# Attention inside a fused kernel: gates turned per token, the gate product on VectorE, TensorE's products regrouped

## What was changed

Tanh is taken of the gates as they come in, by token, into a padded tile; four whole 128 x 128 transposes turn it, into the upper halves of the two PSUM banks that hold the attention output, and ScalarE scales it out of there. VectorE multiplies the attention output by the gate straight out of PSUM, so the ScalarE copy is gone; the product of q and carry moves from VectorE to GpSimd. On TensorE `front` is split into `bias` and `scores`, and each tile's order becomes bias, ranks, head columns, gate turn, scores, attend, increments. VectorE works one tile behind instead of two. GpSimd's constants come before the first mask, the scatter before the masks, and the loads have another order; the routing weights are loaded by ScalarE's queue.

```diff
-        gate_rows = sb("gate_rows_scale", [P, 1], F32, ga)
-        gate_half = sb("gate_half", [P, 2], F32, ga)
-        gate = [sb(f"gate{i}", [P, HH * P], F32, ga) for i in range(4)]
-        oT = [sb(f"oT{i}", [P, 2, 2 * P], F32, ga) for i in range(2)]
+        og_pad = [sb(f"og_pad{i}", [P, HH, 2, 64], F32, ga) for i in range(NG)]
+        gate = [sb(f"gate{i}", [P, 2, 2 * P], F32, ga) for i in range(2)]
...
-        BIAS, SCORES, OUT_T, OUT, STATE = bank[0:2], bank[2:4], psum[:, 4:6], bank[6], bank[7]
+        BIAS, SCORES, OUT, STATE = bank[0:2], bank[2:4], bank[6], bank[7]
+        OUT_T, GATE = psum[:, 4:6, 0:2 * P], psum[:, 4:6, 2 * P:4 * P]
...
+                wait(sp, update_ready, n - B + 1)
                 sp.dma_start(kv_tok[b][:], tok[i * P:(i + 1) * P, :]).then_inc(tok_in[b], 16)
 
             def gate_load(n):
                 c, b = divmod(n, B)
                 i = b * NC + c
-                wait(sp, og_ready, n - B + 1)
-                sp.dma_start(og_tok[b][:, 0:DM], o_tok[i * P:(i + 1) * P, :]).then_inc(og_in[b], 16)
+                wait(sp, tanh_ready, n - B + 1)
+                sp.dma_start(og_tok[b][:], o_tok[i * P:(i + 1) * P, :]).then_inc(og_in[b], 16)
...
-            sp.wait_ge(pads_made, 1)
+            loads(0)
             gate_load(0)
-            loads(0)
-            gate_load(1)
-            gate_load(2)
-            loads(1)
             rows_store(0)
             group_rows(0)
-            for n in range(B):
+            query_rows(0)
+            loads(1)
+            gate_load(1)
+            for n in range(1, B):
                 query_rows(n)
             loads(2)
+            gate_load(2)
+            rows_store(1)
             loads(3)
-            rows_store(1)
-            for n in range(3, 6):
-                gate_load(n)
             group_rows(1)
-            sp.wait_ge(head_out_made, 1)
-            for o in range(2):
-                for g, w in ((0, wg), (E, wog)):
-                    for r in range(2):
-                        sp.dma_start(head_out[64 * o:64 * o + D, 2 * r:2 * r + 2, o, D1 + g:D1 + g + E],
-                                     w.rearrange("(j o r d) e -> o r d j e", j=2, o=2, r=2)[o, r]).then_inc(route_in, 16)
+            gate_load(3)
             sp.dma_start(rms_gain[:, 0:DM], rms_g.partition_broadcast(P)).then_inc(gain_in, 16)
             sp.dma_start(rms_gain[:, DM:], rms_g[DM - TAIL:DM].partition_broadcast(P)).then_inc(gain_in, 16)
             for n in range(B, NT):
                 carry_rows(n)
                 loads(n)
                 query_rows(n)
-                if n + 2 < NT:
-                    gate_load(n + 2)
+                gate_load(n)
...
-            def gated_heads(n):
-                pool.wait_ge(oT_copied, n + 1)
-                pool.wait_ge(gate_ready, n + 1)
-                wait(pool, head_ready, n - 1)
-                q = slice(0, M2)
-                pool.tensor_tensor(zT[n % 2][q].rearrange("p s t -> p (s t)"), oT[n % 2][q].rearrange("p r t -> p (r t)"),
-                                   gate[n % 4][q], ALU.mult).then_inc(z_ready, 1)
+            def carried(n):
+                c, b = divmod(n, B)
+                pool.wait_ge(qk_in[b], 32 * c + 32)
+                pool.wait_ge(carry_in[b], 32 * c)
+                wait(pool, chunk_done, n - 1)
+                q = slice(0, 64 + D)
+                pool.tensor_tensor(qa[n % 2][q].rearrange("p a t -> p (a t)"), qk_sb[b][q, 0].rearrange("p a t -> p (a t)"),
+                                   carry[b][q].rearrange("p a t -> p (a t)"), ALU.mult).then_inc(qa_ready, 1)
...
+            constants()
             mask(0, 0)
             weigh(0)
             mask(0, 1)
-            constants()
...
-            for i in range(NT + 1):
-                if i >= 1:
-                    gated_heads(i - 1)
+            for i in range(NT):
+                if B <= i + 1 < NT:
+                    carried(i + 1)
                 if B <= i < NT - B:
                     fade(i)
+                if 2 * B <= i < NT - B:
+                    scatter(i - 2 * B)
                 if i + 1 < NT:
                     mask(i + 1, 0)
                 if i + 1 < NT - B:
                     weigh(i + 1)
                 if i + 1 < NT:
                     mask(i + 1, 1)
-                if 2 * B <= i < NT - B:
-                    scatter(i - 2 * B)
-                elif i in (NT - B, NT - B + 1):
...
             def gates(n):
+                b = n % B
+                if n < NG:
+                    act.wait_ge(pads_made, n + 1)
+                act.wait_ge(og_in[b], 16 * (n // B) + 16)
+                wait(act, og_ready, n - NG + 1)
+                nc.scalar.activation(og_pad[n % NG][:, :, :, 0:D].rearrange("p (r j) o d -> p j o r d", r=2),
+                                     og_tok[b][:].rearrange("p (j o r d) -> p j o r d", j=2, o=2, r=2), ACT.Tanh, scale=0.5).then_inc(tanh_ready, 1)
+
+            def route_loads():
+                act.wait_ge(head_out_made, 1)
+                for o in range(2):
+                    for g, w in ((0, wg), (E, wog)):
+                        for r in range(2):
+                            act.dma_start(head_out[64 * o:64 * o + D, 2 * r:2 * r + 2, o, D1 + g:D1 + g + E],
+                                          w.rearrange("(j o r d) e -> o r d j e", j=2, o=2, r=2)[o, r]).then_inc(route_in, 16)
+
+            def gate_copy(n):
                 act.wait_ge(og_ready, n + 1)
-                wait(act, z_ready, n - 3)
-                t = gate[n % 4][0:M2]
-                nc.scalar.activation(t, BIAS[1][0:M2], ACT.Tanh, scale=gate_rows[0:M2, 0:1]).then_inc(tanh_ready, 1)
-                act.wait_ge(tanh_ready, n + 1)
-                nc.scalar.activation(t, t, ACT.Copy, bias=0.5, scale=0.5).then_inc(gate_ready, 1)
+                wait(act, z_ready, n - 1)
+                nc.scalar.activation(gate[n % 2][0:M2], GATE[0:M2], ACT.Copy, bias=0.5, scale=0.5).then_inc(gate_ready, 1)
 
             def gate_exp(g):
...
-            def outputs(n):
-                act.wait_ge(chunk_done, n + 1)
-                wait(act, z_ready, n - 1)
-                nc.scalar.activation(oT[n % 2][0:M2], OUT_T[0:M2, :, 0:2 * P], ACT.Copy).then_inc(oT_copied, 1)
...
-                    outputs(i - 1)
                 if i % B == 2 and i >= B:
                     gate_exp(i // B - 1)
                 if i % B == 1 and i // B + 2 < NC:
@@ -861,10 +851,11 @@
                 if i + 1 < NT:
                     weights(i + 1, 0)
                     weights(i + 1, 1)
-                if i + 3 < NT:
-                    gates(i + 3)
-                if i >= 3:
-                    double_tail(i - 3)
+                    gate_copy(i + 1)
+                if i + 2 < NT:
+                    gates(i + 2)
+                if i >= 2:
+                    double_tail(i - 2)
...
-            def carried(n):
-                c, b = divmod(n, B)
-                dve.wait_ge(qk_in[b], 32 * c + 32)
-                dve.wait_ge(carry_in[b], 32 * c)
-                wait(dve, chunk_done, n - 1)
-                q = slice(0, 64 + D)
-                dve.tensor_tensor(qa[n % 2][q].rearrange("p a t -> p (a t)"), qk_sb[b][q, 0].rearrange("p a t -> p (a t)"),
-                                  carry[b][q].rearrange("p a t -> p (a t)"), ALU.mult).then_inc(qa_ready, 1)
+            def gated_heads(n):
+                dve.wait_ge(chunk_done, n + 1)
+                dve.wait_ge(gate_ready, n + 1)
+                wait(dve, head_ready, n - 1)
+                q = slice(0, M2)
+                dve.tensor_tensor(zT[n % 2][q].rearrange("p (r j) t -> p r (j t)", r=2), OUT_T[q], gate[n % 2][q], ALU.mult).then_inc(z_ready, 1)
...
-            for i in range(NT + 2):
-                if i >= 2:
-                    floor(i - 2)
-                if B <= i + 1 < NT:
-                    carried(i + 1)
-                if i >= 2:
-                    invert(i - 2)
-                    scaled(i - 2)
-                if i + 1 < NT:
-                    probs(i + 1, 0)
-                if i >= 2:
-                    head_sum(i - 2)
+            for i in range(NT + 1):
                 c = i // B
-                ranked = i % B == 2 and c >= 1
-                if ranked:
-                    dve.wait_ge(ranks_made, c)
-                if i < NT - B:
-                    update(i)
-                if ranked:
-                    rank_read(c - 1)
-                if i + 1 < NT:
-                    probs(i + 1, 1)
+                if i >= 1:
+                    gated_heads(i - 1)
+                    if i - 1 < NT - B:
+                        update(i - 1)
+                if i == NT:
+                    w1_low(0, 1)
+                    pick_rows(1)
+                    for r in range(2):
+                        w2_low(0, r)
                 if i % B == 0 and c + 2 < NC:
                     rows_scan(c + 2)
                 if i % B == 1 and c >= 1:
@@ -1254,6 +1231,18 @@
```

(107 more changed lines are left out.)

## The computation

```python
for t in range(S):
    m_new = np.maximum(f_gate[:, :, t] + m, i_gate[:, :, t])
    f_stab = np.exp(f_gate[:, :, t] + m - m_new)
    i_stab = np.exp(i_gate[:, :, t] - m_new)
    m = m_new
    C = f_stab[..., None, None] * C + i_stab[..., None, None] * np.einsum('bhd,bhe->bhde', vt, kt)
    n = f_stab[..., None] * n + i_stab[..., None] * kt
    h_tilde = np.einsum('bhde,bhe->bhd', C, qt)
    denom = np.maximum(np.abs(np.einsum('bhd,bhd->bh', n, qt)[:, :, None]), 1.0)
    y[:, :, t] = 1.0 / (1.0 + np.exp(-o_gate[:, :, t])) * h_tilde / denom
x = y.transpose(0, 2, 1, 3).reshape(B * S, H * D)      # 3072 x 320
# experts: e = argmax(x @ w_gate); x = gate_w * eom[e] * relu(x @ w1[e]) @ w2[e]
# then RMS norm, (silu(xn @ w_gate) * (xn @ w_val)) @ w_out
```

## Where the time went without the edit

| | |
|---|---|
| median of 3 runs | 860.68 us (858.24 to 862.46) |
| span of the profiled execution | 860.8 us |
| busy: PE, DVE, ACT, POOL | 825.0, 515.2, 390.6, 151.7 us |
| PE busy in 24 to 48, 72 to 96, 120 to 144, 144 to 168 us (of 24) | 23.2, 23.5, 22.9, 21.3 us |
| first and last product of `gated_heads` | 26.1, 170.4 us |

### Profiler output for the unedited kernel

One profiled execution on the slowest core, in us unless ns is written; L12 is line 12 of the kernel. 1 busy time (PEld: TensorE's weight loads), 2 busy tenths in 40 slices (PEclk: granted clock), 3 DMA queues, 4 the chain that ended last, 5 costly groups with the idle time before them and its releaser, 6 DMA issues.

```text
span 860.8 us, 18328 instructions
## 1 busy us (share of the span) xinstructions
PE 825.0 (96%) x6221; PEld 741.1 (86%) x6221; DVE 515.2 (60%) x1085; ACT 390.6 (45%) x727; POOL 151.7 (18%) x234
## 2 busy tenths in 40 slices
PE   6999998897999999999999999999999999999994
PEld 3877776697999999999998888888888888888884
DVE  5588877886787887887873354354354354344331
ACT  5555554353877767777752323323233233233221
POOL 3667776520000000000000001001001001001001
PEclk8999999797999999999999999999999999999998
DMA  6677778579999989899921001100100100100000
GB/s 187 157 189 208 211 215 230 177 240 303 283 279 271 284 263 273 256 275 290 319 83 32 15 1 33 36 0 31 37 0 30 37 0 30 37 0 30 1 1 30
DMA packets 74605, 115.72 MB, mean 134 GB/s; under 512 B 10920, under 2 KB 43208, under 8 KB 74552
## 3 DMA queue, kind: packets, MB, share of 16 engines
q1 hardware_dynamic: 71864, 106.37, 42.3%
q0 software_dynamic: 2688, 8.68, 2.8%
HBM read 97.18 MB, written 17.83 MB: 134 GB/s over the span
## 4 chain that ended last, share of the span: by engine, by line
PE 78%; POOL 9%; issue 5%; DMA 3%; DVE 2%; SPq 2%; ACT 1%; POOLq 0%; another core or an unknown queue 0%; DVEq 0%; ACTq 0%
PE psum L1577 46%; PE psum L1699 5%; PE psum L1698 5%; PE psum L1697 5%; PE psum L1649 4%; PE psum L1651 4%; PE psum L1650 4%; POOL zT L690 3%; POOL prob_T L664 2%; POOL x_by_expert L700 2%; PE psum L1569 1%; PE psum L1676 1%; PE psum L1520 1%; POOL v_weighted L674 1%; PE psum L1475 1%
## 5 line engine op out<-in xcount | busy, mean ns | idle before, releaser
L1433 DVE TENSOR_TENSOR gated_lo<-gated,gated_hi 128x512 fp32r<-128x512 f32 x72 | 49.8, 692 | 182.3 <-ACT gated_hi L939 171.3
L934 ACT ACTIVATE sigm_sb<-psum 128x512 f32<-128x512 f32 x72 | 43.1, 598 | 251.3 <-PE psum L1577 236.5
L1577 PE MATMUL psum<-nT_hi,w_gv_hi 128*128 128x512 f32 x432 | 122.8, 393 | 1.8 <-DVE nT_lo L1420 1.8
L1577 PE MATMUL psum<-nT_lo,w_gv_hi 128*128 128x512 f32 x432 | 122.5, 392 | 0.0
L1577 PEld LDWEIGHTS psum<-nT_lo,w_gv_hi 128*128 128x128 f32 x432 | 81.5, 189 | 18.0
L764 POOL DMA_INDIRECT out<-out_rows,slot_idx x24 | 23.3, 969 | 389.7 <-ACT out_rows L948 384.2
L1577 PEld LDWEIGHTS psum<-nT_hi,w_gv_hi 128*128 128x128 f32 x432 | 79.0, 189 | 14.6 <-issue 2.1
L1577 PE MATMUL psum<-nT_hi,w_gv_lo 128*128 128x512 f32 x288 | 89.1, 391 | 0.0
L1697 PE MATMUL psum<-w_out_hi,gated_hi 128*128 128x320 f32 x288 | 89.1, 309 | 0.0
L1699 PE MATMUL psum<-w_out_hi,gated_lo 128*128 128x320 f32 x288 | 89.0, 309 | 0.0
L1698 PE MATMUL psum<-w_out_lo,gated_hi 128*128 128x320 f32 x288 | 88.9, 309 | 0.0
(11 more groups left out here) (226 smaller groups left out, 1587.7 us busy)
## 6 DMA issues: line engine op xcount, KB each, us to landing
w_raw<-w SPq DMA_DIRECT2D x38, 640.0 KB, 6.4
w_raw<-w SPq DMA_DIRECT2D x38, 512.0 KB
w_raw<-w SPq DMA_DIRECT2D x76, 128.0 KB
kv_tok<-tok SPq DMA_DIRECT2D x24, 324.0 KB
qk_sb<-qk SPq DMA_DIRECT2D x48, 160.0 KB
x_tile<-x_by_expert SPq DMA_DIRECT2D x12, 386.0 KB, 3.1
y_sorted<-y_tile SPq DMA_DIRECT2D x12, 323.0 KB, 5.7
og_tok<-o_tok SPq DMA_DIRECT2D x24, 160.0 KB, 4.7
```

Of the source, the lines that this page charges most:

```text
L934: nc.scalar.activation(sigm_sb[f % 2][:], bank[2 * (f % 2)][:], ACT.Sigmoid).then_inc(sig_ready, 1)
L1433: dve.tensor_tensor(gated_lo[f % 4][:], gated[f % 2][:], gated_hi[f % 4][:].bitcast(F32), ALU.subtract).then_inc(hv_lo, 1)
L1577: m = mm(dst, w, x, start=(n == 0), stop=(n == len(terms) - 1))
```

## Timing with the edit

Slower: a run takes 1.2% more time than it did.

The changed kernel takes 869.18 us (median of 4 runs, 865.39 to 875.8), the kernel before 859.46 us beside it (857.48 to 862.46). The ratio is 1.0116, 95% interval 1.0079 to 1.0153: it is slower, where 855 us was forecast, and lies outside the stated range. All ratios here leave out executions more than 1.5% above a kernel's fastest; since the changed kernels scatter more than the kernel before, the median of all their runs is given beside each ratio.

What follows compares the result with a forecast made beforehand. TensorE's order and short waits were to set the pace, VectorE close behind. Of about 0.8 us a tile (19 us) most should not arrive: 0.25 us over 23 tiles, about 6 us, giving 855 us, range 848 to 863.

Steps and rivals of the forecast that it cites:

- GpSimd only swaps one product for another: GpSimd in the attention part: exchanging one product for another was its only change; no cost was given.
- the 0.5 us a tile that the head product waited for its input: TensorE's head-product weight loads: their 11.0 us wait for GpSimd, about 0.5 us a tile over 23 tiles, goes away.
- The clock, put at nothing: TensorE in the attention part: its order and short waits set the pace; the forecast has no term for its clock.
- A tile of 5.85 us in place of 6.1: Attention part: estimated period of 5.85 us a tile, 0.25 us less over 23 tiles, about 6 us.
- The cycle: VectorE in each tile: gated heads, wait for head product (1.3 us), floor, inverse, scaling, both probability products, next gated heads.
- The gate turn: TensorE in each tile: four whole transposes cost 0.8 us in place of 1.1 us, 0.3 us less.
- The change of the start: Start of the kernel: it changes, like the end, by a microsecond or less.
- The other side: Between gated heads and floor: routing steps, plus GpSimd's load waits; 0.3 us a tile more gives 868 us; slower 0.16.
- The waits for loads that it feared: GpSimd's queue: its product for the carry waits for loads ahead of the masks, part of the way to 868 us.

## Looking back

### Why the prediction was wrong

**What decided the time.** The loss of 1.2% is TensorE's clock, and it fell because VectorE kept TensorE waiting. In the profiled executions the first 17 steps from one gate product to the next took 109.3 us after and 101.5 us before. Four of them lie in two stretches at 1.2 GHz, 24 and 7 us long, and took 34.5 us in place of 24.4; the other 13 took 74.8 us in place of 77.1. Each of the two falls came after a wait of TensorE for VectorE, of 1.4 and 1.6 us, where the kernel before had none over 0.5 us in the tiles up to 144 us. With the waits filled by products of no use the clock stayed at 1.00, and the same four steps took 23.9 us.

**Why VectorE was late.** GpSimd's 1.27 us product of q and carry starts as VectorE begins its routing and row steps, and VectorE's products of SBUF tiles stand still until it ends: 1.20, 1.08 and 0.91 us on average, where they take 0.19, 0.27 and 0.28 us without it. VectorE then makes the state and the gate product late, and TensorE waits for them. With GpSimd's product held back until VectorE reads PSUM, by one wait and another order of GpSimd's step, TensorE's waits for the gate product went from 8.8 to 1.9 us, and the kernel took 856.4 us, a ratio of 0.9934 to the kernel before in place of 1.0116. The collision is not the only thing that makes such waits: with the carry product back on VectorE there was none, but VectorE had 0.69 us more in each tile, waits of 0.9 to 1.4 us and falls remained, and the median of 12 executions was 870.75 us.

**The step that failed: GpSimd only swaps one product for another.** In busy time it is true: GpSimd's is 147.1 us after and 151.7 before, and both products take 1.27 us. But the product before ran at another moment of VectorE's step. Even then VectorE paid 0.55 us for its 32-column product, more than twice the 0.19 us it needs alone, beside GpSimd's masks; now it pays 1.20 beside the moved product. VectorE's four kinds of products that collide lost about 9.4 us between 30 and 150 us after (4 x 1.01, 3 x 0.81, 3 x 0.63 and one of 1.1), against about 3.7 us before (4 x 0.36, 4 x 0.44, 3 x 0.17). So the 0.5 us a tile that the head product waited for its input did not go away either: its weight loads waited 14.3 us after and 11.0 us before.

**The clock, put at nothing.** The forecast priced a wait of TensorE as the wait. In the changed kernel the two falls inside the tiles cost about 10 us, by the same four steps before (10.1 us less) and at a held clock (10.6 us less), and that is more than the whole loss in the tiles, 7.8 us. Its four runs rank by the mean clock: 865.4 us at 0.961, 868.5 at 0.955, 869.9 at 0.954, 875.8 at 0.940, 4.9 us for each hundredth. An estimate from this slope: the kernel before has 0.975, two hundredths more, which is 10 us, about the 9.7 us that were lost. One gap of 1.5 us put into the kernel before made the clock fall as well, but for some 3 us only and at 0.3%: what costs is the length of the fall. The Trainium skill, page "TensorE: Matmul & The Clock Gate", section "What's actually happening", says that activity releases the throttle and that 1.2 GHz is the default. The traces agree that the lower level comes after idle time, but not that work soon ends it: in the 24 us from 69 us on TensorE was busy all through and stayed at 0.51.

**A tile of 5.85 us in place of 6.1.** The cycle was named rightly: gate product, head product, floor to probabilities. As long as the clock held, its size was nearly right too: 5.75 us a step, where the same 13 steps of the kernel before take 5.93, so 0.18 us less in place of 0.25. With the collisions taken away a step took 5.32 us, against 5.77 us for the same 12 steps of the changed kernel; so the cycle had more to give than was forecast, and the collision took most of it.

**The smaller terms.** The gate turn went from 1.1 to 0.7 us a tile; 0.3 us less was forecast, and that held. The change of the start was put at a microsecond or less, and that was too little: it is 4.4 us shorter in the profiled executions (first `attend` at 18.8 against 23.2 us). The loads were not to blame: with the gates loaded two tiles ahead, the ratio was 1.008, interval 1.0052 to 1.0109.

**The other side.** The sentence on the way to a slower kernel named the routing steps between the gate product and the floor and gave 868 us. The place was right, and GpSimd's product beside them stretches them; but the time (869.2 us measured) came out by luck. It was to come of 0.3 us more in every tile, and the tiles at a full clock are 0.18 us shorter, while four steps lost 10 us to the clock. The waits for loads that it feared were not there (GpSimd's carry product waited 0.9 us in all, and for TensorE).

**Open.** Why some falls last 3 us and others 24 or 51 is not explained, nor why waits of 1.4 and 2.3 us at 131 and 139 us in the changed kernel were followed by none. How the 1.8% divides was not measured in one run. An estimate: 0.45 us in each of 23 steps is 10 us for VectorE's shorter cycle, and the mean clock, 0.954 before the product was held back and 0.967 after, is 6 us at 4.9 us for each hundredth; together they make the 15 us. GpSimd's new order in the step was not tried without the wait. Whether the swap pays at all against the old split was not settled, since the kernel that undid it built a new chain. And beyond the tiles the gain stops: the kernel with the carry product held back, fill, and the last scatters and the first expert's choice moved begins the experts' second layer 7.6 us sooner than before, and ends 8.4 us sooner.

### What to carry to other kernels

When a product moves from one engine to GpSimd, ask beside which VectorE instructions it will run, not only how long it takes: short VectorE products of two SBUF tiles can take on its whole length, and the ones here that read PSUM did not. Put it where VectorE reads PSUM, if need be with a wait that looks useless. And where TensorE is busy for 98% of its time, count a new idle stretch of about a microsecond as a risk for its clock, not as a certain fall, and look at the granted clock of every run before believing a median.

### What the runs showed of the hardware

- A VectorE product of 128x32 elements took 1.20 us beside GpSimd's 1.27 us product, and 0.19 us without it. `tensor_scalar` on 128x8 did the same (1.33 against 0.22 us), while the two products for y and the logits, which read PSUM, took 0.49 and 0.28 us, beside GpSimd's product (where it was held back) or not.
- One idle stretch of 1.5 us on TensorE, in a kernel that had kept it busy, was followed by half the clock for some 3 us. In the changed kernel and its variants idle stretches of about 0.9 us and more were followed by falls of 3 to 51 us; in one of 51 us, with the rank products behind the head product, TensorE was busy for 50.8 of 51 us at 0.50.
- Not every idle stretch is followed by a fall: with 2.28 us of it from 137 us on, TensorE was busy for 1.7 of 4 us in the changed kernel, and the clock stayed at 1.00.
- The scatter between executions comes with the clock: the kernel with the carry product on VectorE ran from 855.87 us at 0.974 to 883.38 us at 0.924, program and chip unchanged.
